# Two buffers each for raw and split queries and keys, loaded two heads ahead and split one head ahead

### What is the reference?

```python
scores = scale * np.matmul(q, k.transpose(0, 1, 3, 2))
log_f = np.log(np.clip(f, 0.0001, 1.0))
cum = np.cumsum(log_f, axis=-1)
decay = cum[:, :, :, None] - cum[:, :, None, :]
scores = np.where(causal, -1000000000.0, scores + decay)
scores = scores - np.max(scores, axis=-1, keepdims=True)
attn = np.exp(scores)
attn = attn / (np.sum(attn, axis=-1, keepdims=True) + 1e-09)
x = np.matmul(attn, v)            # heads joined: 2304 x 512
...
g = x @ w_gate                    # gated layer, 512 -> 1536 -> 512
x = (g * (1.0 / (1.0 + np.exp(-g))) * (x @ w_val)) @ w_out
...
for e in range(E):                # 8 experts, 512 -> 1024 -> 512
    out += P[:, e:e + 1] * (np.maximum(x @ w1[e], 0.0) @ w2[e])
```

### What does the change do?

Raw and split queries and keys get two buffers each, used by heads in turn, and a semaphore of loading each. The load for the head after the next is issued at S0, and head 1 is loaded at the start, before the routing weights. The three splitting operations move from S3 to S1 of the head before (with the same lags behind it). For the room, one row buffer of the cumulated gates moves to the end of the memory.

```diff
-        QKS = at("qk_split", o, [PARTS, 3, SEQ], F32R); o += 12 * SEQ
-        QKRAW = at("qk_raw", o, [PARTS, 2, SEQ], F32); o += 8 * SEQ
+        QKS, QKRAW = [], []
+        for i in range(2):
+            QKS.append(at(f"qk_split{i}", o, [PARTS, 3, SEQ], F32R)); o += 12 * SEQ
+            QKRAW.append(at(f"qk_raw{i}", o, [PARTS, 2, SEQ], F32)); o += 8 * SEQ
...
             def load_qk(i, j):
 
-                need(sp, s_klo, heads(i, j, 1, 0))
-                need(sp, s_qlo, heads(i, j, 1, 0))
+                need(sp, s_klo, heads(i, j, 1, -1))
+                need(sp, s_qlo, heads(i, j, 1, -1))
...
             load_qk(-1, 0)
             load_v(-1, 0)
+            load_qk(-1, 1)
             sp.dma_start(WRAW[:], w_route).then_inc(s_wr, 16)
...
                 if (kind, b) == ("S", 0):
-                    if head_exists(i, a + 1):
-                        load_qk(i, a + 1)
+                    if head_exists(i, a + 2):
+                        load_qk(i, a + 2)
...
-                if (kind, b) == ("S", 3) and head_exists(i, a + 1) and behind(i, lag, "q_lo"):
+                if (kind, b) == ("S", 1) and head_exists(i, a + 1) and behind(i, lag, "q_lo"):
                     q_lo(i, a + 1)
...
             def qk_hi(i, j):
-                act.wait_ge(s_qk, heads(i, j, 32, 32))
-                need(act, s_score, heads(i, j, NU, 0))
-                act.activation(QKS[:, 0:2, :], QKRAW[:], ACT.Copy).then_inc(s_qkhi, 1)
+                act.wait_ge(s_qk[j % 2], heads(i, j - j % 2, 16, 32))
+                need(act, s_score, heads(i, j, NU, -NU))
+                act.activation(QKS[j % 2][:, 0:2, :], QKRAW[j % 2][:], ACT.Copy).then_inc(s_qkhi, 1)
...
-                if (kind, b) == ("S", 3) and head_exists(i, a + 1) and behind(i, lag, "qk_hi"):
+                if (kind, b) == ("S", 1) and head_exists(i, a + 1) and behind(i, lag, "qk_hi"):
                     qk_hi(i, a + 1)
...
-                if (kind, b) == ("S", 3) and head_exists(i, a + 1) and behind(i, lag, "k_lo"):
+                if (kind, b) == ("S", 1) and head_exists(i, a + 1) and behind(i, lag, "k_lo"):
                     k_lo(i, a + 1)
```

More of the change, by code:

```diff
@@ L229, in build @@
         PTL = at("probs_t_lo", o, [PARTS, PT_LEN], F32R); o += 4 * PT_LEN
-        NCB[1] = at("neg_cum_rows1", o, [PARTS, SEQ], F32); o += 4 * SEQ
         VH = at("v_hi", o, [PARTS, NT, 3 * HD], F32R); o += 12 * NT * HD
         VL = at("v_lo", o, [PARTS, NT, 3 * HD], F32R); o += 12 * NT * HD
-        QKS = at("qk_split", o, [PARTS, 3, SEQ], F32R); o += 12 * SEQ
-        QKRAW = at("qk_raw", o, [PARTS, 2, SEQ], F32); o += 8 * SEQ
+        QKS, QKRAW = [], []
+        for i in range(2):
+            QKS.append(at(f"qk_split{i}", o, [PARTS, 3, SEQ], F32R)); o += 12 * SEQ
+            QKRAW.append(at(f"qk_raw{i}", o, [PARTS, 2, SEQ], F32)); o += 8 * SEQ
         assert o <= O_H
@@ L306, in build @@
         HR = at("gated_raw", o + 4 * GF * GC, [PARTS, GF, GC], F32)
-        assert BASE + o + 8 * GF * GC <= 229344
+        o += 8 * GF * GC
+        NCB[1] = at("neg_cum_rows1", o, [PARTS, SEQ], F32); o += 4 * SEQ
+        assert BASE + o <= 229344
         PS = ctx.enter_context(nc.psum_tensor("psum", [PARTS, 8 * 512], F32))
@@ L331, in build @@
         s_cqt = sem("cum_turned"); s_cq = sem("cum_col_done"); s_idz = sem("ident_zeroed"); s_seen = sem("wait_seen"); s_vz = sem("v_tail_zeroed")
-        s_qk = sem("qk_loaded"); s_v = sem("v_loaded")
+        s_qk = [sem("qk_loaded0"), sem("qk_loaded1")]; s_v = sem("v_loaded")
         s_nb = [sem("neg_cum_loaded0"), sem("neg_cum_loaded1")]
@@ L532, in load_qk @@
             def load_qk(i, j):
-                need(sp, s_klo, heads(i, j, 1, 0))
-                need(sp, s_qlo, heads(i, j, 1, 0))
+                need(sp, s_klo, heads(i, j, 1, -1))
+                need(sp, s_qlo, heads(i, j, 1, -1))
                 for half in range(2):
-                    sp.dma_start(QKRAW[HD * half:HD * half + HD, :, :], qk[bass.ds(heads(i, j, 1, 0), 1)].rearrange(
-                        "a d t s -> d (a t) s")).then_inc(s_qk, 16)
+                    sp.dma_start(QKRAW[j % 2][HD * half:HD * half + HD, :, :], qk[bass.ds(heads(i, j, 1, 0), 1)]
+                                 .rearrange("a d t s -> d (a t) s")).then_inc(s_qk[j % 2], 16)
             def load_v(i, j):
@@ L684, in q_lo @@
                 pool.wait_ge(s_qkhi, heads(i, j, 1, 1))
-                pool.tensor_tensor(QKS[:, 2, :], QKRAW[:, 0, :], QKS[:, 0, :].bitcast(F32), ALU.subtract)\
+                split, raw = QKS[j % 2], QKRAW[j % 2]
+                pool.tensor_tensor(split[:, 2, :], raw[:, 0, :], split[:, 0, :].bitcast(F32), ALU.subtract)\
                     .then_inc(s_qlo, 1)
@@ L1011, in k_lo @@
                 dve.wait_ge(s_qkhi, heads(i, j, 1, 1))
-                k = QKS[HD:PARTS, 1, :]
-                dve.tensor_tensor(k, QKRAW[HD:PARTS, 1, :], k.bitcast(F32), ALU.subtract).then_inc(s_klo, 1)
+                k = QKS[j % 2][HD:PARTS, 1, :]
+                dve.tensor_tensor(k, QKRAW[j % 2][HD:PARTS, 1, :], k.bitcast(F32), ALU.subtract).then_inc(s_klo, 1)
             def x_lo(i, j, k):
@@ L1311, in scores @@
                         n = min(512 - (off + a) % 512, KEYS[t] - a)
-                        k = QKS[:, 1, a:a + n]
+                        split = QKS[j % 2]
+                        k = split[:, 1, a:a + n]
                         last = three(PS[0:r, off + a:off + a + n],
-                                     [(QKS[:, w, PARTS * t:PARTS * t + r], k) for w in (0, 2)], True, True)
+                                     [(split[:, w, PARTS * t:PARTS * t + r], k) for w in (0, 2)], True, True)
                         a += n
```

### What does the profiler show before the change?

One profiled execution on the slowest core, in us unless ns is written; L12 is line 12 of the kernel. 1 busy time (PEld: TensorE's weight loads), 2 busy tenths in 40 slices (PEclk: granted clock), 3 DMA queues, 4 the chain that ended last, 5 costly groups with the idle time before them and its releaser, 6 DMA issues.

```text
span 2300.4 us, 34785 instructions
## 1 busy us (share of the span) xinstructions
PE 2216.8 (96%) x12567; PEld 2030.4 (88%) x12567; DVE 1632.6 (71%) x3443; ACT 1043.4 (45%) x1878; POOL 1200.6 (52%) x978
## 2 busy tenths in 40 slices
PE   5799999999999789999999999999999999999999
PEld 5699999999989678888898888888888988988888
DVE  7889889889767686666677666666676666666665
ACT  5677778778633223333333333333343333333332
POOL 6666666566446224545547445445456454445443
PEclk9899999999999899999999999999999999999999
DMA  4333333333321012222221321221221312212212
GB/s 141 91 94 110 108 105 110 105 102 106 103 74 37 28 55 61 68 74 63 66 74 56 101 71 59 74 73 56 74 73 56 101 56 73 74 57 72 74 60 69
DMA packets 142011, 178.58 MB, mean 78 GB/s; under 512 B 10448, under 2 KB 112848, under 8 KB 138768
## 3 DMA queue, kind: packets, MB, share of 16 engines
q1 hardware_dynamic: 141840, 176.36, 25.2%
HBM read 171.53 MB, written 4.79 MB: 77 GB/s over the span
## 4 chain that ended last, share of the span: by engine, by line
PE 79%; DVE 10%; issue 4%; ACT 3%; POOL 3%; DMA 1%; SPq 0%; POOLq 0%; DVEq 0%
PE psum L1285 48%; PE psum L1425 28%; PE psum L1353 2%; PE psum L1331 1%; DVE gated_hi L1060 1%; DMA qk_raw<-qk 1%; DVE gated_lo L1063 1%; DVE probs_t_lo L1006 1%; ACT probs L789 1%; DVE probs L982 1%; DVE probs L1000 1%; DVE qk_split L1013 1%; POOL w_pieces_lo L700 1%; POOL u_lo L705 1%; POOL decay L671 1%
## 5 line engine op out<-in xcount | busy, mean ns | idle before, releaser
L700 POOL TENSOR_TENSOR w_pieces_lo<-w_pieces,w_pieces_hi 128x768 fp32r<-128x768 f32 x192 | 406.0, 2136 | 725.4 <-DVE w_pieces L1111 725.4
L1223 DVE SCALAR_TENSOR_TENSOR acc<-psum,route_p,acc 128x512 f32<-128x512 f32 x540 | 403.6, 749 | 256.1 <-PE psum L1285 255.6
L1285 PE MATMUL psum<-u_hi,hidden_lo 128*128 128x512 f32 x1152 | 460.0, 399 | 0.0
L1285 PE MATMUL psum<-u_hi,hidden_hi 128*128 128x512 f32 x1152 | 451.6, 392 | 7.2 <-DVE hidden_lo L1196 4.2
L1285 PE MATMUL psum<-u_lo,hidden_hi 128*128 128x512 f32 x1152 | 457.7, 397 | 0.0
L1425 PE MATMUL psum<-x_pieces_hi,w_pieces_hi 128*128 128x384 f32 x1344 | 452.1, 336 | 0.0
L1425 PE MATMUL psum<-x_pieces_hi,w_pieces_lo 128*128 128x384 f32 x1344 | 451.2, 336 | 0.0
L905 ACT ACTIVATE hidden_hi<-z 128x384 fp32r<-128x384 f32 x288 | 148.8, 524 | 421.2 <-DVE z L1191 194.8
L833 ACT ACTIVATE w_pieces_hi<-w_pieces 128x768 fp32r<-128x768 f32 x192 | 183.4, 955 | 270.8 <-DMA w_pieces<-w_expert 214.4
L1425 PEld LDWEIGHTS psum<-x_pieces_hi,w_pieces_hi 128*128 128x128 f32 x1344 | 254.6, 189 | 24.5
L1425 PE MATMUL psum<-x_sums_lo,w_pieces_hi 128*128 128x384 f32 x768 | 260.1, 339 | 0.0
(11 more groups left out here) (129 smaller groups left out, 4251.6 us busy)
## 6 DMA issues: line engine op xcount, KB each, us to landing
w_pieces<-w_expert SPq DMA_DIRECT2D x192, 256.0 KB, 3.1
u_raw<-w_expert SPq DMA_DIRECT2D x96, 512.0 KB, 4.7
g_raw<-w_gated SPq DMA_DIRECT2D x24, 1024.0 KB, 5.1
qk_raw<-qk SPq DMA_DIRECT2D x64, 288.0 KB, 4.3
g_raw<-w_gated SPq DMA_DIRECT2D x24, 512.0 KB, 3.4
neg_cum_rows<-neg_cum SPq DMA_DIRECT2D x32, 288.0 KB, 4.6
out<-acc SPq DMA_DIRECT2D x18, 256.0 KB, 3.4
v_raw<-v_main SPq DMA_DIRECT2D x32, 128.0 KB, 2.0
```

Source lines behind the costliest of these rows:

```text
L700: pool.tensor_tensor(WL[n % 2][:, a:b, :], WR[n % 2][:, a:b, :], WH[n % 2][:, a - A22:b - A22, :].bitcast(F32), ALU.subtract).then_inc(s_w ...
L1223: dve.scalar_tensor_tensor(out=acc, in0=y, scalar=p, in1=acc, op0=ALU.mult, op1=ALU.add)\
L1285: last = pe.matmul(out_ap, a, b, start=start and i == 0, stop=stop and i == len(passes) - 1)
```

### What were the times without the change?

| What | Value |
| --- | --- |
| median of 3 runs (lowest to highest) | 2305.71 us (2304.42 to 2306.8) |
| the profiled execution's own time; its span | 2302.21 us; 2300.4 us |
| PE, PEld busy | 2216.8 us (96%), 2030.4 us (88%) |
| DVE, ACT, POOL busy | 1632.6 us (71%), 1043.4 us (45%), 1200.6 us (52%) |
| mean granted TensorE clock | 0.986 of full speed |
| load of a head's queries and keys | 288.0 KB, 4.3 us median from issue to landing |

### Did it help?

The kernel needs nearly the same time, 0.44% more.

The changed kernel took 2315.86 us (median of 5 runs, 2313.05 to 2317.92) against 2305.71 us before (5 runs beside it, 2304.42 to 2306.8): a ratio of 1.0044, 95% interval 1.0032 to 1.0055, about 10 us slower. The profiled execution took 2314.16 us, with a span of 2312.3 us.

What follows compares the result with a forecast made beforehand. PE was taken to bound the woven part, DVE to be fullest in the first hundred microseconds. Gains 4.5 + 2.6 us, less about 2 (DVE order) and up to 1 (start), plus 1 to 2 (POOL): about 6, 2299.7 us, range 2292 to 2305.

Steps and rivals of the forecast that it cites:

- the key remainder leaves the place right before the next scores: First hundred microseconds: moving the key remainder earlier removes PE's waits for it, 2.6 us in seven times.
- The woven part: Where attention is woven with the gated layer: no matrix work is removed, so at most one or two microseconds gained.
- The load term: Queries and keys asked for a head earlier: takes away ACT's 4.5 us of idle time in five waits.
- The start: Kernel start: may lose up to 1 us, as 288 KB more go out ahead of routing weights and cumulated gates.
- The help for POOL: Woven part: fewer stops of POOL behind the split may give back 1 to 2 us.
- The other side as I named it: First batch: ACT's split exposed ahead of exponentials costs 8 us; with 4 us more, about 2311 us; slower given 0.08.

### Why was the prediction wrong?

I forecast 2299.7 us, 6 us faster; the kernel took 2315.86 us, 10 us slower.

**The main cause.** The key remainder, one DVE operation per head, was put ahead of operations that PE awaits. With that operation alone back at its old place and everything else of the change kept, the kernel took 2299.67 us: 16 us less than as changed, and 5 us less than before the change. In the first batch it had stood ahead of the remainders of the first transposed probabilities: PE waited there for 10.2 us in heads 1 to 7, and for 1.4 us with the key remainder back. In the woven part it stood ahead of the remainder of a head's output, which the next transposes await: PE's waits for that remainder grew from 5.1 to 10.6 us, and were 5.0 us with the key remainder back.

**The step that failed** is "the key remainder leaves the place right before the next scores", which I counted as 2.6 us of gain. I booked what PE had waited at the old place and never asked what stands behind the new one. DVE was the fullest engine of the first hundred microseconds, and from 300 to 450 us it was busy for 131.70 of 150 us; an operation moved forward there delays what stands behind it. PE's 2.6 us of waits did go, but the new place cost 5.7 us in the first batch (0.98 us longer than before the change, against 4.71 us shorter with the key remainder moved back) and 8.3 us in the woven part (8.06 us longer, against 0.27 us shorter), by the starts of the heads in the traces. That is 14 us; the spans of these two traced executions differ by 13.4 us, and the medians by 16.2 us.

**The woven part** I held to one or two microseconds, because PE was busy there for 145.96 of 150 us. A full PE bounds what can be gained, not what can be lost: the part became 8.06 us longer.

**Why 0.76 us cost up to 1.9 us.** The key remainder took 0.76 us when alone, but at the place where PE then stood still longest it ran beside POOL and took 1.18 us, and it pushed the next DVE operation further into POOL's work, where that lasted 1.27 us instead of 0.59 us; PE stood still for 1.78 us. Whether the query remainder on POOL is the culprit was tried: with it cut to a ninth, the woven part still lost 9.93 us, and POOL's next operation came up and met the key remainder instead. How much of the woven loss is the order on DVE and how much the lengthening by POOL stays open: both early places tried for the key remainder, after the second and after the third scores, changed both.

**The load term** was right in mechanism and too small. With the second buffers and the early loads alone (the split at its old place, head 1 loaded after the start) the kernel took 2296.49 us, ratio 0.9965 with interval 0.9952 to 0.9977. The first batch gained 7.46 us, though PE still waited for the key remainder before the scores; I had put 4.5 us for the load and taken off 2 us. So the good half of this change is worth about 8.5 us, and the move of the split, which I counted as a help, cost 17 us.

**The start** I priced at up to 1 us; it cost 2.85 us. The load of head 1 is two transfers of 288 KB (64 of them for 32 heads); I had counted one. Issued ahead of the routing weights, they put off the issue of these by 1.3 us (from 3.53 to 4.82 us), and the weights landed 4.7 us after their issue instead of 3.2 us. ACT waits for them before its first split, which began at 6.86 us before and at 9.71 us after. With that load issued behind the gates' rows the start came back, but then ACT, which wants to split head 1 early, waited 7.1 us for it, and only 2 us of the time came back, within the scatter of the runs.

**The help for POOL** of 1 to 2 us in the woven part was not there: PE's waits for the gated weights' remainders stayed at 3.1 us.

**The other side as I named it** was ACT's split ahead of the first exponentials, 8 us in the first batch. It is not the main cause: with ACT's split left early and only the key remainder moved back, the first batch was 4.71 us shorter than before the change. It may have cost something: with the whole split at its old place the first batch was 7.46 us shorter, so ACT's early split, POOL's early query remainder and the early load of head 1 have 2.75 us between them, and these were not separated.

That the kernel with the key remainder back took 2299.67 us, the time that I had forecast for the change, is chance: two errors of opposite sign met there, a start that lost 2.8 us instead of up to 1 us and early loads that were worth more than I had booked.

### What carries over to other kernels?

A second buffer and an earlier load are one change, doing the work on it earlier is another: price them apart, and take the second only where nothing that is awaited stands behind the new place. When an operation is moved within an engine's order, list what then stands behind it and who awaits that; on an engine that is nearly nine tenths busy, count no place as free until that list is made. For loads at the start, look for what an engine reads first, however small, and keep it ahead of everything larger.

### What did the runs show of the hardware?

The norm of 64x576 probabilities on DVE was held up by POOL for as long as POOL went on without a pause. With the query remainder alone back at its old place this norm lasted 4.21 us where it takes 0.51 us: it started 0.07 us ahead of POOL's query remainder (1.39 us), and ended 0.31 us after POOL's two weight remainders behind it (2.48 us). In the woven part of that kernel 21 of the 23 norms on record ran beside POOL's remainders, and each ended 0.31 to 0.33 us after the last POOL instruction ahead of a pause; averaged over the 23 it lasted 2.41 us. That kernel took 37 us more than the changed one.

The Trainium skill, page "SBUF — State Buffer", section "Who interferes with whom", says that VectorE and GpSimd share one pair of ports, that certain VectorE operations (`tensor_scalar`, as this norm is, can be among them) take it whole, that a VectorE operation with both inputs in SBUF contends with a GpSimd operation that reads SBUF, and that the one that comes second is blocked, not slowed, until the other's instruction is over. The trace agrees that it is a block: 0.51 us became 4.21 us, about the length of POOL's three instructions (1.39 and 2.48 us) and of most of the norm itself. The key remainder, with both inputs in SBUF, agrees as well: 0.76 us alone, 1.18 us beside the query remainder. The trace goes beyond it in one point: the norm did not get in between POOL's instructions. A DVE subtraction did: with the key remainder after the third scores, `gated_lo` (1.32 us instead of 0.44 us) was over 1.1 us before the second of two weight remainders on POOL (2.73 us together). Who came first cannot be told from the norm's recorded start, since another POOL instruction, a select of 0.23 us begun 0.13 us earlier, was still running then.

The small transfer of the routing weights, 16 KB, took 4.7 us to land with two more transfers of 288 KB of queries and keys ahead of it, and 3.2 us without them.
